# Attention and a two-layer block: one max and bias per pair of heads, output copy on ScalarE, and the weight splits moved

## The diff under test

- Attention, VectorE: the max of both heads is one reduction over two banks whose result is written into PSUM behind the scores; one product makes both biases from there. The scores, the bias and the exponentials are signalled once per unit, not once per head.
- The output copy goes from VectorE to ScalarE, and both halves of a pair are stored by one transfer of 384 KB instead of two of 192 KB.
- The matmul with the mask is made in quarters: 64 rows by 64 columns, four of them instead of two full ones.
- The filling matmuls ahead of each product with v (STEADY) are one instead of three.
- The setup of VectorE waits no longer ahead of the first unit; it runs behind the second. The gate weights have a semaphore of their own, and the third and fourth units' q and k are issued in another order relative to the constants.
- Weights: GpSimd splits six chunks during attention; the other ten are split in the steps of MLP block 0, high part on ScalarE, low part on VectorE, in the order in which the steps need them. Their loads begin in the last units of attention.

```diff
-W_EARLY = 10
-W_EVERY = 3
+W_ORDER = (0, 2, 4, 6, 8, 9, 10, 1, 11, 3, 5, 7, 12, 13, 14, 15)
+W_EARLY = 6
+W_LOAD = {3: 0, 7: 1, 11: 2, 14: 3, 18: 4, 22: 5}
+W_POOL = {6: 0, 10: 1, 14: 2, 17: 3, 21: 4, 27: 5}
+W_STEP = {0: 6, 1: 7, 2: 8, 3: 9, 4: 10, 5: 11, 6: 12, 8: 13, 10: 14, 12: 15}
-STEADY = 3
+STEADY = 1
...
-            out_t = sb("out_t", [P, 2, HALF], F32, ph)
+            out_t = sb("out_t", [P, 2, S], F32, ph)
...
+        def late(c):
+
+            return W_ORDER.index(c) + 1 - W_EARLY
+
...
             def load_w(c):
                 sp.dma_start(raw_chunk(c), w_mlp[c]).then_inc(raw_in[c], 16)
-            sp.dma_start(sight[:], sights).then_inc(sight_in, 16)
+            for i in range(2):
+                sp.dma_start(sight[64 * i:64 * i + 4], sights).then_inc(sight_in, 16)
             load_qk(0)
             sp.dma_start(cf[:], coef).then_inc(coef_in, 16)
             load_qk(1)
+            load_qk(2)
             sp.dma_start(cst[:], consts).then_inc(consts_in, 16)
             load_v(0)
-            sp.dma_start(wg_sb[:], w_gate).then_inc(consts_in, 16)
-            for d in range(2, RING):
-                load_qk(d)
+            load_qk(3)
+            sp.dma_start(wg_sb[:], w_gate).then_inc(gate_in, 16)
             for d in range(1, RING):
                 load_v(d)
             for d in range(UNITS + O_LAG):
                 if d + RING < UNITS:
-                    sp.wait_ge(scores_ready, 2 * d + 2)
+                    sp.wait_ge(scores_ready, d + 1)
                     load_qk(d + RING)
                 done = d - V_LAG
                 if 0 <= done < UNITS - RING:
                     sp.wait_ge(out_t_ready, done + 1)
                     load_v(done + RING)
-                if d % W_EVERY == 0 and d // W_EVERY < W_EARLY:
-                    load_w(d // W_EVERY)
-                if d >= O_LAG:
-                    u = d - O_LAG
-                    sp.wait_ge(out_t_copied, u + 1)
-                    sp.dma_start(xt_dram[u // 2][:, (u % 2) * HALF:(u % 2 + 1) * HALF],
-                                 out_t[:, u % 2]).then_inc(out_t_stored[u % 2], 16)
+                if d in W_LOAD:
+                    load_w(W_ORDER[W_LOAD[d]])
+                if d >= O_LAG and (d - O_LAG) % 2:
+                    p = (d - O_LAG) // 2
+                    sp.wait_ge(out_t_copied, 2 * p + 2)
+                    sp.dma_start(xt_dram[p], out_t[:, p % 2]).then_inc(out_t_stored[p % 2], 16)
                 if d in X_LOAD:
                     if d == X_LOAD[0]:
-                        for hf in range(2):
-                            sp.wait_ge(out_t_stored[hf], 16 * KT)
+                        for j in range(2):
+                            sp.wait_ge(out_t_stored[j], 16 * (KT // 2))
                     load_x_half(sp, 0, X_LOAD.index(d))
-            for c in range(W_EARLY, 2 * WCH):
-                load_w(c)
+                if d >= UNITS - RING and W_EARLY + d - (UNITS - RING) < 2 * WCH:
+                    load_w(W_ORDER[W_EARLY + d - (UNITS - RING)])
+            for c in range(W_EARLY + O_LAG + RING, 2 * WCH):
+                load_w(W_ORDER[c])
             for b in range(1, BLOCKS):
                 if b == 1:
-                    for hf in range(2):
-                        sp.wait_ge(out_t_stored[hf], 16 * PAIRS)
+                    for j in range(2):
+                        sp.wait_ge(out_t_stored[j], 16 * (PAIRS // 2))
                 if b > 1:
                     store_block(sp, b - 2)
                 for part in range(2):
...
             pe.wait_ge(setup_pool, 2)
             warm(WARM)
-            pe.wait_ge(mask_ready, 2)
+            pe.wait_ge(mask_ready, 4)
             for d in range(UNITS + V_LAG):
                 if d < UNITS:
                     j, s0 = d % RING, 2 * (d % 2)
                     pe.wait_ge(qk_in[j], 16 * (d // RING) + 16)
                     if d >= 2:
-                        pe.wait_ge(exp_done, 2 * (d - 2) + 2)
-                    for i in range(2):
-                        pe.matmul(PS[:, s0 + i, 0:SW], sel[:], mask[:, d % 2, :], start=True, stop=False, skip_group_check=True)
+                        pe.wait_ge(exp_done, d - 1)
+                    for half in (0, SPAN):
+                        for i in range(2):
+                            rows = slice(64 * i, 64 * i + 64)
+                            pe.matmul(PS[half:half + SPAN, s0 + i, 0:SW], sel[rows, half:half + SPAN], mask[rows, d % 2, :],
+                                      start=True, stop=False, skip_group_check=True)
                     for w in range(WINS):
                         g, half = w // 2, 64 * (w % 2)
                         for i in range(2):
...
-                        pe.wait_ge(w_lo_done, WCH)
+                        pe.wait_ge(w_lo_done, KT)
+                    if st.in_period(0) and f == FT // 2:
+                        pe.wait_ge(late_lo_done, late(2 * KT - 1))
...
-                        pe.wait_ge(w_lo_done, WCH + f // 2 + 1)
+                        c = WCH + f // 2
+                        if W_ORDER.index(c) < W_EARLY:
+                            pe.wait_ge(w_lo_done, W_ORDER.index(c) + 1)
+                        else:
+                            pe.wait_ge(late_lo_done, late(c))
...
                 act.wait_ge(x_in, b * 32 + (16 * (q // 2) + 16))
                 act.activation(x_quarter(0, b, q, act), raw_quarter(q), ACT.Copy).then_inc(x_hi_done, 1)
-            for d in range(UNITS):
-                if d >= RING:
-                    act.wait_ge(prob_t_ready, d - RING + 1)
-                for i in range(2):
-                    act.wait_ge(bias_done, 2 * d + i + 1)
-                    for g in range(GROUPS):
-                        last = act.activation(prob[:, d % RING, i, g], PS[:, 2 * (d % 2) + i, g * KEYS:(g + 1) * KEYS], ACT.Exp,
-                                              scale=SCALE, bias=bias[:, d % 2, i, g:g + 1],
-                                              accum_out=rsum[:, d % 2, i, g:g + 1])
+            def split_w(c):
+
+                act.wait_ge(raw_in[c], 16)
+                act.activation(wslice(c, 0, act), raw_chunk(c), ACT.Copy).then_inc(late_hi_done, 1)
+
+            for d in range(UNITS + O_LAG):
+                if d < UNITS:
+                    if d >= RING:
+                        act.wait_ge(prob_t_ready, d - RING + 1)
+                    act.wait_ge(bias_done, d + 1)
+                    for i in range(2):
+                        for g in range(GROUPS):
+                            last = act.activation(prob[:, d % RING, i, g], PS[:, 2 * (d % 2) + i, g * KEYS:(g + 1) * KEYS], ACT.Exp,
+                                                  scale=SCALE, bias=bias[:, d % 2, i, g:g + 1],
+                                                  accum_out=rsum[:, d % 2, i, g:g + 1])
                     last.then_inc(exp_done, 1)
+                if d >= O_LAG:
+                    u = d - O_LAG
+                    act.wait_ge(out_t_ready, u + 1)
+                    if u >= 4:
+                        act.wait_ge(out_t_stored[u // 2 % 2], 16 * (u // 4))
+                    act.activation(out_t[:, u // 2 % 2, (u % 2) * HALF:(u % 2 + 1) * HALF], PS[:, 6 + u % 2, 0:HALF],
+                                   ACT.Copy).then_inc(out_t_copied, 1)
             act.wait_ge(setup_dve, 5)
             for st in pipelined(act, BLOCKS, FT, 1):
...
+                    if st.in_period(0) and st.m in W_STEP:
+                        split_w(W_ORDER[W_STEP[st.m]])
...
+            dve.wait_ge(sight_in, 32)
+            for i in range(2):
+                rows = slice(64 * i, 64 * i + 4)
+                dve.tensor_copy(sel[rows, :], sight[rows, 0:P]).then_inc(mask_ready, 1)
+                dve.tensor_copy(mask[rows].rearrange("p a n -> p (a n)"), sight[rows, P:P + 2 * SW]).then_inc(mask_ready, 1)
+
+            def setup():
+
...
-            chain = Chain(dve, setup_dve)
-            dve.wait_ge(consts_in, 32)
...
                 dve.tensor_tensor(x_quarter(1, b, q, dve), raw_quarter(q),
                                   x_quarter(0, b, q, dve).bitcast(F32), ALU.subtract).then_inc(x_lo_done, 1)
-            for d in range(UNITS + O_LAG):
+            def split_w(c):
+
+                dve.wait_ge(late_hi_done, late(c))
+                dve.tensor_tensor(wslice(c, 1, dve), raw_chunk(c), wslice(c, 0, dve).bitcast(F32),
+                                  ALU.subtract).then_inc(late_lo_done, 1)
+
+            for d in range(UNITS + T_LAG):
                 if d < UNITS:
-                    for i in range(2):
-                        dve.wait_ge(scores_ready, 2 * d + i + 1)
-                        dve.tensor_reduce(neg_max[:, d % 2, i], PS[:, 2 * (d % 2) + i, 0:SW].rearrange("p (g k) -> p g k", g=GROUPS),
-                                          AX.X, ALU.max, negate=True).then_inc(max_done, 1)
-                        dve.wait_ge(max_done, 2 * d + i + 1)
```

(75 more changed lines are left out.)

## The program it belongs to

```python
# attention: q, k, v are (4, 8, 768, 64); 8 memory keys and values per head
for c in range(S // 32):
    k_full = concat(mem_k, k[:, :, c*32-16 : c*32+40])   # cut at the ends; v_full likewise
    scores = scale * q_c @ k_full.T
    scores -= scores.max(-1)
    a = exp(scores)
    a = a / (a.sum(-1) + 1e-9)
    out[c] = a @ v_full
x = out.transpose(0, 2, 1, 3).reshape(3072, 512)
# dense MLP: w_in is (512, 2048), w_out (2048, 512)
h = x @ w_in
P = a0 + a1*h + a2*h*h + a3*h*h*h
Q = 1 + abs(b0)*abs(h) + abs(b1)*h*h
x = (P / (Q + 1e-6)) @ w_out
# experts: w1 is (8, 512, 1024), w2 (8, 1024, 512)
e = argmax(x @ w_gate); gate = softmax(x @ w_gate)[e]
out = gate * (relu(x @ w1[e]) @ w2[e])
```

## Baseline

| | |
|---|---|
| time, median of 3 runs | 1121.68 us (1121.41 to 1122.85) |
| profiled execution, its own time | 1123.91 us |
| its span | 1121.8 us |
| busy: PE, PEld | 1038.6, 843.4 us |
| busy: DVE, ACT, POOL | 723.2, 567.5, 430.5 us |
| moved by DMA | 86.90 MB |

### Its profile

How to read it: one execution, slowest core, us unless ns; L and a number is a source line. 1 busy time by engine, 2 the same in 40 slices (tenths; PEclk the granted TensorE clock), 3 DMA queues, 4 the chain that set the end, 5 groups by cost and what they waited for, 6 DMA issues and landing times.

```text
span 1121.8 us, 20600 instructions
## 1 busy us (share of the span) xinstructions
PE 1038.6 (93%) x6308; PEld 843.4 (75%) x6309; DVE 723.2 (64%) x1409; ACT 567.5 (51%) x1212; POOL 430.5 (38%) x391
## 2 busy tenths in 40 slices
PE   7877789899999999999999999956999999999996
PEld 4555567688888888888888887744888888888885
DVE  3999968867896797688689778783325243522221
ACT  4455436667667667766666665633214242421211
POOL 1656747654345344434434433431212121212211
PEclk8999999999999999999999999966999999999999
DMA  8899740001001000100100102115414223011100
GB/s 245 266 296 300 225 167 1 19 1 57 20 1 56 0 19 0 56 19 0 56 2 17 38 1 95 57 38 211 155 38 145 79 83 142 33 37 42 37 32 14
DMA packets 35415, 86.90 MB, mean 77 GB/s; under 512 B 4514, under 2 KB 14882, under 8 KB 35368
## 3 DMA queue, kind: packets, MB, share of 16 engines
q1 hardware_dynamic: 30808, 73.70, 19.9%
q0 software_dynamic: 4560, 12.59, 3.3%
HBM read 68.97 MB, written 19.66 MB: 79 GB/s over the span
## 4 chain that ended last, share of the span: by engine, by line
PE 74%; DVE 15%; issue 3%; POOL 3%; ACT 2%; DMA 1%; SPq 0%; DVEq 0%; POOLq 0%; ACTq 0%
PE PS L533 20%; PE PS L551 19%; PE PS L648 14%; PE PS L682 13%; DVE bias L851 2%; DVE g_sb L910 2%; PE PS L668 2%; DVE neg_max L848 2%; PE PS L574 2%; DVE den L905 1%; POOL g_lo L1164 1%; POOL den L1167 1%; DVE out_t L863 1%; DVE prob_t L857 1%; PE PS L633 1%
## 5 line engine op out<-in xcount | busy, mean ns | idle before, releaser
L533 PE MATMUL PS<-xs,weights 128*128 (+1 forms) x1152 | 283.7, 395 | 0.7 <-DVE num L918 0.7
L551 PE MATMUL PS<-weights,g_hi 128*128 128x512 f32 x768 | 240.3, 394 | 14.4 <-POOL g_lo L1164 14.4
L533 PEld LDWEIGHTS PS<-xs,weights 128*128 128x128 f32 x1152 | 212.7, 188 | 44.2 <-DVE num L918 1.1
L1164 POOL TENSOR_TENSOR g_lo<-g_sb,g_hi 128x512 fp32r<-128x512 f32 x96 | 124.5, 1296 | 307.3 <-ACT g_hi L750 299.8
L551 PEld LDWEIGHTS PS<-weights,g_hi 128*128 128x128 f32 x768 | 144.2, 190 | 48.8 <-issue 13.1
L551 PE MATMUL PS<-weights,g_lo 128*128 128x512 f32 x384 | 150.8, 393 | 0.0
L648 PE MATMUL PS<-weights,xg_hi 128*128 x448 | 143.5, 402 | 3.3 <-DVE xg_lo L1097 1.7
L736 ACT ACTIVATE b_ln<-PS,cf 128x512 f32<-128x512 f32 x96 | 66.2, 689 | 137.9 <-PE PS L533 137.2
L682 PE MATMUL PS<-weights,h_hi 128*128 x432 | 135.8, 395 | 0.0
L1167 POOL TENSOR_TENSOR den<-den,b_r 128x512 f32<-128x512 f32 x96 | 124.1, 1293 | 11.6 <-ACT b_r L756 11.6
L905 DVE SCALAR_TENSOR_TENSOR den<-den,b_r 128x512 f32<-128x512 f32 x96 | 71.1, 740 | 67.3 <-POOL den L1167 67.3
(11 more groups left out here) (204 smaller groups left out, 1680.6 us busy)
## 6 DMA issues: line engine op xcount, KB each, us to landing
e_raw<-w_exp SPq DMA_DIRECT2D x35, 512.0 KB, 5.1
qk<-qk_all SPq DMA_DIRECT2D x32, 480.0 KB, 6.3
vw<-v_all SPq DMA_DIRECT2D x32, 288.0 KB, 5.8
w_raw<-w_mlp SPq DMA_DIRECT2D x16, 512.0 KB, 6.5
attention_out_t<-out_t SPq DMA_DIRECT2D x32, 192.0 KB, 4.1
x_raw<-attention_out_t SPq DMA_DIRECT2D x12, 512.0 KB, 5.5
mlp_out<-x SPq DMA_DIRECT2D x6, 1024.0 KB, 5.0
x_raw<-w_exp SPq DMA_DIRECT2D x5, 512.0 KB
```

What stands on the lines that cost most here:

```text
L533: last = pe.matmul(PS[:, 4 + f % 2, :], w[:, wp], rhs, start=k == 0, stop=k == 3 * KT - 1)
L551: last = pe.matmul(PS[:, s, :], gp[:, f % 2, s * P:(s + 1) * P], w[:, wp], start=f == 0 and k == 0, stop=f == FT - 1 and k == 2)
L1164: pool.tensor_tensor(g_lo[:, q], g_sb[:], g_hi[:, q].bitcast(F32), ALU.subtract).then_inc(g_lo_done, 1)
```

## Expected

VectorE was taken to bound attention, with transfers next, and GpSimd's splits to slow MLP block 0 beyond TensorE's pace. Attention's 21 us plus block 0's 8 us made 29 us, so 1092.5 us, likely range 1081 to 1102.

## On the chip

Change in run time: -2.2%.

The kernel with the change took 1097.06 us (median of 4 runs, 1095.53 to 1099.29) against 1122.26 us of the kernel before in the same comparison; the ratio is 0.9776, with a 95% interval of 0.9756 to 0.9796. It is faster by 25.2 us. The profiled spans are 1095.6 and 1121.8 us.

A forecast was written before the change was run, and what follows sets the result against it.

The forecast's parts named there:

- attention's 21 us: Attention: 12 us from shorter units, 6 us from four weight chunks fewer, 3 us from an earlier first max.
- 12 us for shorter units: Attention: 0.4 to 0.5 us saved in each of some 27 units as the limit turns from VectorE to transfers.
- My 1.1 MB a unit: Attention: bytes moved by a unit of two heads with its share of weights and x, about 1.1 MB.
- VectorE bound attention before: Attention before: VectorE carries the chain, about 4.0 us for one unit of two heads.
- The max, the bias and the copy taken from VectorE: Attention: 1.2 to 1.6 us a unit off VectorE, which could then do a unit in about 2.7 us.
- Attention turns from VectorE to transfers, floor about 3.5 us a unit: Attention: transfers become the limit, with a floor of about 3.5 us a unit near 320 GB/s.
- My way of counting bytes at 320 GB/s: Attention: about 1.1 MB a unit near 320 GB/s gives a floor of about 3.5 us.
- Four weight chunks fewer ahead of the end, 6 us as transfer time: Attention: four weight chunks (2.1 MB) fewer to move ahead of its end give 6 us more.
- First max not behind the constants, 3 us: Start of attention: the first max no longer waits behind the constants, giving 3 us.
- MLP block 0, 8 us, a step just fits into TensorE's 5.4 us: MLP block 0: splits on ScalarE and VectorE let a step just fit 5.4 us; ten steps give about 8 us.
- The rival, SyncE's queue behind ScalarE's copy: Attention: SyncE's queue, waiting for ScalarE's copy, starves units; splits lengthen ScalarE's MLP chain: 1126 us; chance of slower 0.02.

## Review

### Why the prediction was right, and where its reasons were not

The forecast was 1092.5 us (1081 to 1102), from 21 us in attention and 8 us in MLP block 0. Measured were 1097.06 us, with 20.7 and 7.4 us in the two traces. **The main cause of the gain is that attention, bound by VectorE before, ends 20.7 us earlier (126.4 instead of 147.1 us), at the pace of its transfers: a unit takes 3.44 instead of 3.93 us in the mean.** The second is block 0's 7.4 us.

**That attention's 21 us came out at 20.7 is in part luck.** I added 12 us for shorter units, 6 for four weight chunks fewer and 3 for the start. The traces have 15.1 us in the units (31 of 0.49 us) where I had 18, 4.2 at the start, and 1.4 behind the last unit, which I hadn't counted. My 1.1 MB a unit are 0.79 MB of inputs, 0.20 of output and the share of six chunks (0.10), with some of x: the floor of 3.5 us already had the four chunks out, and 6 us more for them counted them, at least in part, twice.

**VectorE bound attention before: right.** It was busy 80.0 of 84 us, and halving the rows of the q, k and v loads in the kernel before left a unit at 3.90 us and the DMA engines at 0.66.

**The max, the bias and the copy taken from VectorE: right in kind, too large in its share.** I gave the 12 us of shorter units to this. With the old max, bias and output copy on VectorE alone put back, and all else of the change kept, attention ended 6.2 us later; the total's ratio to the kernel before was 0.9837 instead of 0.9776, about 7 us. The other parts had already taken 14.5 us off, and the transfers let VectorE's part give no more. It isn't the number of maxima that was dear, but the bias: 2 x 0.600 us before, 0.164 us after. The timeline of the kernel before shows what it waited for:

```profile
61.88 1.15 POOL L1147 TENSOR_TENSOR prob<-prob,rinv 128x576 f32<-128x576 f32 x1 [2.37 <-DVE rinv L871]
62.17 0.88 DVE L851 TENSOR_SCALAR bias<-neg_max 128x3 f32<-128x3 f32 x1
```

Three numbers a row take 0.88 us and end at 63.05 us, with GpSimd's product (63.03 us); one that meets no GpSimd operation takes 0.17 us. With its input in PSUM the bias took 0.164 us in the mean and never more than 0.17, while the small operation that prepares the row sums (rsafe) in the same trace, of the same 128x6 but with its input in SBUF, took 0.470 us in the mean and 2.35 us beside a subtraction of GpSimd. That is what the Trainium skill has in SBUF — State Buffer, in the section on the two separate sides: a VectorE operation in a two-port mode and a GpSimd operation exclude each other for a whole instruction. Both traces agree; in which mode the bias ran they don't show.

**Attention turns from VectorE to transfers, floor about 3.5 us a unit: right, but not for all units.** The DMA engines were busy 1.03 of the time at 307 GB/s and a unit took 3.44 us in the mean: 2.75 us in the first ten, and 3.77 us in the others, where the wait for loads had grown: in the middle of the stage loads of q and k needed 12.9 us to land instead of 6.3. With the columns of the q, k and v loads halved it took 2.89 us and attention ended 19.3 us earlier; with 384 KB a pair added it took 3.8 us. My way of counting bytes at 320 GB/s had no base, though: the same engines moved 411 GB/s when weight chunks, with a last store of the output and a load of x, were under way (124 to 134 us of the kernel after), and 236 GB/s at 0.97 with the rows halved.

**Four weight chunks fewer ahead of the end, 6 us as transfer time: right size, another reason where it was tried.** This is the step whose reason failed. The kernel before with the weight part alone ended attention 5.5 us earlier, but its pace was still VectorE's (a unit 3.77 us). It has three long units fewer, six of about 4.96 us instead of nine, with most others at 3.52: in a long unit GpSimd's subtraction of a chunk (2.35 us) holds back a small VectorE operation. Those three make 4.3 us. What the four chunks are worth as bytes in the kernel after, where the transfers do hold the units, wasn't run; at the price that added loads had there (0.37 us for 0.20 MB) their 2.1 MB would be 4 us, an estimate.

**First max not behind the constants, 3 us: right.** The first exponential came 4.2 us earlier, and with the start alone put back attention ended 3.4 us later. So an early start is kept in this stage; that it is because the first refill is issued earlier too is argued, not shown.

**Not in the sum:** the last exponentials to the first product of the MLP shrank from 11.6 to 10.3 us. Between the kernel before with the weight part alone (attention ends at 141.59 us) and the kernel after with VectorE's part undone (132.59 us) lie 9.0 us. The start has 3.4 to 4.2 of them; what the quartered mask and the fewer filling matmuls have of the rest was not tried apart. The pair stores have hardly any of it: with two stores a pair attention ended at 126.75 instead of 126.40 us.

**MLP block 0, 8 us, a step just fits into TensorE's 5.4 us: nearly.** Measured were 7.4 us, and g_sb at 0.76 us in each step. Ten steps of 6.45 us brought to 5.4 would be 10.5 us; for taking 8 I gave no working. A step with a split took 5.78 us in place of 6.45, since ScalarE's split of 0.95 us lies between its two halves of the activation; only from about step 6 on did TensorE set the pace.

**The sum came 4.6 us short, and 3.0 of them are the clock's, as the two traces have it.** Of the rest, 0.9 is missing in the two stages (28.1 instead of 29 us), and 2.0 lie between the traces and the medians (spans 26.2 apart, medians 25.2), in the median before (1122.26 in this comparison, 1121.68 in the forecast), in 0.2 us of block 0's gain lost again by step 87 and in rounding, less 1.3 us gained in routing and experts. The 3.0 us were lost in the middle of the last MLP block. TensorE idles about 2.5 us there in both kernels; behind it the granted clock was 0.57 in the kernel after, near the lower of its two levels (1.2 of 2.4 GHz), and 1.00 in the kernel before. Stretches there, after, then before:

```profile
652.00:660.00 8.00, 7.09 (x24) 6.05 (x25) 5.96 (x13) 1.86 (x3) 2.54 (x2) 0.57 0.70 270
```

```profile
681.00:689.00 8.00, 8.00 (x45) 6.81 (x46) 6.88 (x14) 5.51 (x11) 3.69 (x3) 1.00 0.60 229
```

It doesn't take the change for that: in the kernel before with halved rows of loads, whose MLP is the same, the clock fell there too, and the 12 products behind the idle stretch took 5.32 us:

```profile
681.57 5.32 PE PS L535 x12
```

In the kernel before they took 2.84 us:

```profile
682.45 2.84 PE PS L533 x12
```

In ten of the eleven traces these products took 4.4 to 5.3 us; only the trace of the kernel before has 2.84. How much of the 3.0 us the medians hold is therefore open.

**The rival, SyncE's queue behind ScalarE's copy: it didn't come.** SyncE waited 9.2 of 84 us for the copies (28 to 112 us). With the columns of the loads halved and the queue's order unchanged it waited 12.7 of 70 us for them, and a unit was 0.55 us shorter all the same, so this wait wasn't the limit. Its longer wait, 36.7 us of the 84, for TensorE's product with v ahead of v's next load, was not taken out alone.

### What to carry to other kernels

Ask first what stands behind the engine that is relieved: here half a microsecond a unit was to be had, the transfers then held the rest, and parts of a change that each relieve the same engine don't add up. Look at single units too: a mean of 3.44 us hid units of 2.75 and of 3.77 us. A tiny VectorE operation that ends with its neighbour on GpSimd is worth more attention than its element count suggests; here it was cured by having its input in PSUM. To test for a transfer limit take bytes from all partitions, not half of the partitions, and see that the busy share falls.

### What the runs showed of the hardware

- A busy share of 1.0 of the DMA engines is no rate: 236 GB/s (q and k in 64 rows, v in 48), 307 GB/s (128 and 96 rows) and 411 GB/s (mostly weight chunks, 128 rows) all showed 0.97 to 1.03.
- Loading half of the rows (q and k 0 to 63 of 128, v 0 to 47 of 96) took 0.31 us off a unit; half of the columns, for the same bytes, took off 0.55 us. The Trainium skill, SBUF — State Buffer, section Door 1, has what would explain it: partitions 0 to 63 reach 8 of the 16 ports, so halved rows of q and k leave those 8 as full as before. The two times agree with it; no run shows the ports themselves. By that rule v's 96 rows also load half of the ports twice as much as the other half; no run here changed that alone.
- Stores and loads cost the same: 384 KB a pair more made a unit 3.82 us as stores and 3.81 us as loads.
- A small VectorE operation with its input in SBUF took 0.17 us alone and 0.88 us beside a product of GpSimd, ending with it; with its input in PSUM it took 0.16 to 0.17 us in all 32 units.
- The clock can fall behind the same idle stretch of TensorE (2.2 to 2.5 us) in one trace and not in another: it fell in ten of eleven traces, and 12 products took 5.32 us in one of them, 2.84 us in the one where it stayed.
